# One expert unit's products reordered, its snapshots given a buffer of their own, and the second expert weights moved by 640 bytes

## The diff under test

Three things are changed. First, `b11_last` moves to the bytes that `a_sb` held in the gated layer (tiles 16 and 17 of `acc` come to lie there later), so it no longer shares bytes with `snap`; ACT's wait for the raw T1 is gone, and ACT takes snapshot 0 between its two copies of the last block, as soon as A11·B11 is done. Second, the first unit's products on TensorE go A11, A12, S2, S1, S3 in place of A11, S2, A12, S1, S3. Third, `pg` is put ahead of `u2` and padded from 576 to 640 bytes, so `u2` goes from byte 211456 to 212096, which is 128 past a multiple of 512; `sums` and `snap` move along by 640 bytes.

```diff
     EX = SM + 1408
-    u2 = at("u2", [P, 2, 2, DM], F32R, EX)
-    sums = at("sums", [P, 4, 2, P], F32, EX + 8192)
-    snap = at("snap", [P, 3, TB], F32, EX + 12288)
-    b11_last = at("b11_last", [P, 2, TB], F32, EX + 12288)
-    pg = at("pg", [P, NT, NG // 2], F32, EX + 16896)
+    pg = at("pg", [P, NT, NG // 2], F32, EX)
+    U2 = EX + 640
+    u2 = at("u2", [P, 2, 2, DM], F32R, U2)
+    sums = at("sums", [P, 4, 2, P], F32, U2 + 8192)
+    snap = at("snap", [P, 3, TB], F32, U2 + 12288)
+    b11_last = at("b11_last", [P, 2, TB], F32, WA + 32768)
...
                 nc.scalar.activation(spare(NPB - 1, T3), b_kv[:, :, 0:TB], ACT.Copy).then_inc(b12_copied, 1)
+                act.wait_ge(prod[A11], 1)
+                snapshot(0, X_BANK[0])
                 nc.scalar.activation(xy[HI][:, i, 2:4, :], b_ring_both[:, :, 0:TB], ACT.Copy).then_inc(b22_hi, 1)
...
-            act.wait_ge(t_raw, 4 * (NPB - 1) + 1)
-            slot(0, 0, behind=False)
+            act.wait_ge(prod[S2], 1)
+            snapshot(1, X_BANK[0])
+            act.wait_ge(c11_ready, 1)
+            relu_hi(B11, 0, 0, Y_BANK)
             t_hi_part(NPB - 1, T1, 1)
...
-            slot(0, 0, 0, 0, behind=False)
+            def first_unit():
+
+                for form in (A11, A12, S1, S2, S3):
+                    pe.wait_ge(form_ready[form], 1)
+                product(A11, B11, 0, X_BANK[0], True)
+                product(A12, B21, 0, Y_BANK, True)
+                pe.wait_ge(t_ready[T2 - T1], 1)
+                pe.wait_ge(snapped[0], 1)
+                product(S2, T2, 0, X_BANK[0], False)
+                pe.wait_ge(t_ready[T1 - T1], 1)
+                product(S1, T1, 0, Z_BANK, True)
+                pe.wait_ge(t_ready[T3 - T1], 1)
+                pe.wait_ge(snapped[1], 1)
+                product(S3, T3, 0, X_BANK[0], False)
+
+            first_unit()
             pe.wait_ge(b22_split, 1)
```

## The computation

```python
# attention, linear form: B=4, H=8, S=576, D=64
q_s = softmax(q, over D);  k_s = softmax(k, over S)
kv  = einsum('bhsd,bhse->bhde', k_s, v)
x   = einsum('bhsd,bhde->bhse', q_s, kv)      # reshaped to 2304 tokens x 512
# gated layer, F = 1024
y   = (((x @ w1) * (x @ w2)) @ w3) @ w_out    # 2304 x 512
# four experts, weighted by normalised probabilities p
out = sum_e p[:, e] * (relu(y @ W1[e]) @ W2[e])   # W1: 512x1024, W2: 1024x512
```

## The kernel as it stood

| | us |
|---|---|
| median of 3 runs | 1209.46 |
| lowest, highest of them | 1208.45, 1213.02 |
| the profiled execution | 1208.86 |
| its span, first to last instruction | 1207.1 |
| TensorE busy | 1172.3 (97%) |
| TensorE weight loads busy | 1069.2 (89%) |
| DVE busy | 611.3 (51%) |
| ACT busy | 295.4 (24%) |
| POOL busy | 297.5 (25%) |

### Profiler output for the unedited kernel

One profiled execution on the slowest core, in us unless ns is written; L12 is line 12 of the kernel. 1 busy time (PEld: TensorE's weight loads), 2 busy tenths in 40 slices (PEclk: granted clock), 3 DMA queues, 4 the chain that ended last, 5 costly groups with the idle time before them and its releaser, 6 DMA issues.

```text
span 1207.1 us, 15947 instructions
## 1 busy us (share of the span) xinstructions
PE 1172.3 (97%) x6112; PEld 1069.2 (89%) x6112; DVE 611.3 (51%) x900; ACT 295.4 (24%) x565; POOL 297.5 (25%) x358
## 2 busy tenths in 40 slices
PE   7788999999999989999999999999999999999998
PEld 6676899999999988888888888888888888888887
DVE  5988432121222385555555555555555555555555
ACT  4436531121121232222222211111222222212111
POOL 2334710000000320422322322323223223224210
PEclk9889999999999999999999999999999999999999
DMA  9686320000000000100000101000000000000012
GB/s 261 145 166 137 86 62 1 1 0 0 0 0 0 35 0 1 36 18 17 35 17 17 35 0 35 17 17 35 17 17 35 17 18 35 6 29 32 3 53 105
DMA packets 45453, 46.56 MB, mean 39 GB/s; under 512 B 22640, under 2 KB 36976, under 8 KB 45424
## 3 DMA queue, kind: packets, MB, share of 16 engines
q1 hardware_dynamic: 45424, 46.18, 14.2%
HBM read 41.46 MB, written 4.72 MB: 38 GB/s over the span
## 4 chain that ended last, share of the span: by engine, by line
PE 89%; DVE 5%; DMA 3%; ACT 2%; issue 1%; SPq 0%; DVEq 0%
PE b_ring L1070 9%; PE b_ring L1071 9%; PE b_ring L1069 9%; PE b_w L1069 7%; PE b_w L1070 7%; PE b_w L1071 7%; PE b_kv L1069 5%; PE b_kv L1070 5%; PE b_kv L1071 5%; PE b_w3t L1069 4%; PE b_w3t L1070 4%; PE b_w3t L1071 4%; PE b_kmax L1070 4%; PE b_kmax L1071 4%; PE b_kmax L1069 4%; DMA kb<-in_k 2%
## 5 line engine op out<-in xcount | busy, mean ns | idle before, releaser
L1030 DVE SCALAR_TENSOR_TENSOR acc<-b_ring,pg,acc 128x512 f32<-128x512 f32 x180 | 135.2, 751 | 115.7 <-PE b_ring L1071 115.7
L411 POOL TENSOR_SCALAR uf<-stage 128x256 fp32r<-128x256 f32 x48 | 19.5, 407 | 570.5 <-PE b_kmax L1071 232.7
L1071 PE MATMUL b_ring<-u,hT 128*128 128x512 f32 x384 | 151.8, 395 | 0.0
L1070 PE MATMUL b_ring<-u,hT 128*128 128x512 f32 x384 | 151.7, 395 | 0.0
L1069 PE MATMUL b_ring<-u,hT 128*128 128x512 f32 x384 | 151.7, 395 | 0.0
L614 ACT ACTIVATE hT<-b_w 128x384 fp32r<-128x384 f32 x72 | 35.4, 492 | 457.9 <-DVE b_w L1008 453.7
L1030 DVE SCALAR_TENSOR_TENSOR acc<-b_kv,pg,acc 128x512 f32<-128x512 f32 x90 | 67.6, 751 | 62.7 <-PE b_kv L1071 62.6
L1069 PEld LDWEIGHTS b_ring<-u,hT 128*128 128x128 f32 x384 | 72.1, 188 | 17.5
L1070 PEld LDWEIGHTS b_ring<-u,hT 128*128 128x128 f32 x384 | 72.1, 188 | 17.5
L1071 PEld LDWEIGHTS b_ring<-u,hT 128*128 128x128 f32 x384 | 72.1, 188 | 17.5
L1069 PE MATMUL b_kv<-u,hT 128*128 128x512 f32 x192 | 76.0, 396 | 0.2 <-issue 0.2
(11 more groups left out here) (170 smaller groups left out, 2773.4 us busy)
## 6 DMA issues: line engine op xcount, KB each, us to landing
stage<-in_moe_w SPq DMA_DIRECT2D x40, 512.0 KB, 3.2
qb<-in_q SPq DMA_DIRECT2D x4, 1152.0 KB, 9.5
kb<-in_k SPq DMA_DIRECT2D x4, 1152.0 KB, 9.7
vb<-in_v SPq DMA_DIRECT2D x32, 144.0 KB, 4.1
out<-acc SPq DMA_DIRECT2D x18, 256.0 KB, 2.0
stage<-in_moe_w SPq DMA_DIRECT2D x16, 256.0 KB, 3.2
wraw<-in_moe_w_out SPq DMA_DIRECT2D x4, 512.0 KB, 7.0
pr<-in_moe_domain_probs SPq DMA_DIRECT2D x1, 36.0 KB, 4.2
```

The costliest lines, as they stand in the source:

```text
L411: nc.gpsimd.tensor_scalar(uf[:, form, HI], of, 1.0, 0.0, ALU.mult, ALU.add).then_inc(pool_hi, 1)
L1030: nc.vector.scalar_tensor_tensor(acc[:, tile, :], O_BANK[t % TT], scale, acc[:, tile, :], ALU.mult, ALU.add).then_inc(acc_added, 1)
L1070: nc.tensor.matmul(ps, w_hi_, x_lo_, start=False, stop=False, skip_group_check=onto)
L1071: return nc.tensor.matmul(ps, w_lo_, x_hi_, start=False, stop=stop, skip_group_check=onto)
```

## Expected

TensorE, busy without a gap in the expert stage, was taken to bound the kernel: 1208.86 - 11.5 (pace) - 1.95 (first unit) + 2.15 (clock) = 1197.6 us, with an eight-in-ten range of 1194.5 to 1209.6 us.

## Timing with the edit

Faster: a run takes 0.69% less time than it did.

| | before | changed |
|---|---|---|
| median of 7 runs, us | 1212.47 | 1202.47 |
| lowest, highest | 1208.45, 1214.18 | 1201.55, 1203.5 |
| the profiled execution | 1208.86 | 1203.01 |
| its span | 1207.1 | 1201.2 |

The ratio of the changed kernel to the one before is 0.9931, with a 95% interval of 0.9918 to 0.9944: 0.7% faster, or 8.4 us. The forecast was 1197.6 us, with a range of 1194.5 to 1209.6 us.

A forecast was written before the change was run, and what follows sets the result against it.

The forecast's parts named there:

- The place of the gain: Expert-stage projections: most of the saving, 11.5 us, comes from moving u2; the first unit adds 1.95 us.
- The rival that the address does nothing: Projections: moving u2 leaves their pace unchanged, giving 1209.1 us; chance 0.23.
- the Trainium skill's rule on 16-byte lines: Projections: both places of u2 are read in full 16-byte lines, so the move changes nothing and 11.5 us are lost.
- The rival of a collision: Projections: u2's new place collides with reads of hT in the same class modulo 512, giving 1220.5 us; chance 0.07.
- The term for the pace: Projections: each of 1728 matmuls with u2 moving gets 6.6 ns shorter, saving 11.5 us.
- a rival of its own at 8.3 us: Projections: some 10 of 36 matmuls start unsteadily and keep the old pace, saving 8.3 us, giving 1200.8 us; chance 0.09.
- the reason given for the term: Projections: u2 starts on a multiple of 512 bytes, the others 128 past one, costing 6.6 ns more per matmul.
- The first unit: Start of expert stage: of the 5.24 us wait 1.95 us leave the path, the rest returns as 3.3 and 2.5 us waits.
- The clock: Behind the first unit's new waits: clock falls until some 4.3 us of dense work are done, losing 2.15 us.
- The rival with the clock up: Behind the first unit: A11's product between the waits keeps the clock up, giving 1195.4 us; chance 0.09.
- The sum: Whole kernel: 1208.86 us less 11.5 (pace) and 1.95 (first unit), plus 2.15 (clock), gives 1197.6 us.
- The range by the clock's bounds: Whole kernel: 1195.2 to 1199.5 us around the likeliest case, for clock losses from nothing to about 2.9 us.

The follow-up runs named there:

- e1: Kernel before with only the placement changed (u2 moved by 640 bytes, pg ahead), first unit as before: 1202.87 us, ratio to the kernel before 0.9934.
- e6: Changed kernel with uf, stationary operand of the seven 384-column products, moved by 128 bytes: the seven take 7.40 us against 7.30; projection keeps 8.21 us.
- e3: Kernel before with every SBUF tile moved by 384 bytes, so u2 starts 384 past a multiple of 512: 36 matmuls take 8.40 us.
- e4: Changed kernel with u2 256 past a multiple of 512 (byte 211712), pg behind snap: 36 matmuls take 8.40 us.
- e5: Changed kernel with tiles moved so that hT and u2 both start 256 past a multiple of 512, pg behind snap: 36 matmuls take 8.20 us.
- e9: Changed kernel with u2 384 past a multiple of 512, 256 bytes beyond hT's class, pg behind snap: 36 matmuls take 8.21 us.
- e11: e4 with hT (and stage, ident, small tiles) moved by 128 bytes into u2's class modulo 256, u2 on the same byte: 36 matmuls take 8.19 us.
- e2: Changed kernel with u2 back on byte 211456 and pg behind snap, first unit still reordered: 1211.52 us, ratio to the kernel before 1.0002.
- e8: Changed kernel with ACT, DVE and TensorE reordered at the start of the expert stage: 1196.43 us, ratio to the kernel before 0.9881.
- e10: Changed kernel with u2 160 past a multiple of 512, 32 bytes beyond hT's class, pg behind snap: 36 matmuls take 8.40 us.
- e7: Changed kernel with u2 192 past a multiple of 512, 64 bytes beyond hT's class, pg behind snap: 36 matmuls take 8.25 us.

## Review

### Why the prediction was right, and where it was not

**The place of the gain** was right. The rival that the address does nothing fell with e1. What the prediction drew from the Trainium skill's rule on 16-byte lines ("SBUF — State Buffer", "Specifications (TRN2)"), that the move changes nothing, fell with it: both places are read in full lines, yet 36 matmuls take 8.40 us on one and 8.20 on the other. The runs say nothing against the rule itself. The rival of a collision fell too, in the very opposite sense: the pace is best where the weights and the moving operand start alike.

**The term for the pace** was too large. Forecast were 6.6 ns for each of 1728 matmuls, 11.5 us; measured were 0.20 us in each of 48 projections, 9.6 us. The difference is the unsteady start, nine distances of 231 ns in each projection. I had seen it in the earlier trace rows, priced it as a rival of its own at 8.3 us, and given it a chance of 0.09 on the argument that kinds of matmul follow each other at their own steady pace. That was read from a kernel in which the projection never reached a steady 226.7 ns. From the first projection to the end the trace has 749.4 - 740.4 = 9.0 us, 0.6 us less than 9.6. They are paid in the products behind each projection. The seven products took, in the kernel before:

```profile
702.15 0.34 PE L1069 MATMUL b_w<-xy_hi,uf 128*128 128x384 f32 x1
...
709.44 0.40 PE L1069 MATMUL b_kv<-u,hT 128*128 128x512 f32 x1
```

That is 7.29 us, against 7.30 in the changed kernel (shown with e6). Added up, the 47 such stretches take 342.7 us before and 343.4 in the changed kernel, 0.7 us more, and the excess lies in the first of the seven products, 1.066 us instead of 1.048 (medians). So 0.02 us of each projection's gain is lost right behind it.

**The step that failed is the reason given for the term.** The prediction said that `u2` was the odd one because its start was a multiple of 512 while all others stood 128 past one. e3 and e4 refute that; e5, e9 and e11 put in its place that moving and stationary operand start in the same class modulo 256. Both rules single out the same tile in the kernel before, since every other pair of operands of a three-matmul product there shared one class. That the number came out nearly right is luck in this respect: the new place satisfied both rules, while a place 256 past a multiple of 512, also off the multiple, gained nothing (e4).

**The first unit** went as written: no wait inside it, 3.38 us and 2.12 us behind it (forecast 3.3 and 2.5), A22 11.27 us after A11's last matmul (forecast 11.3), 1.98 us won (forecast 1.95).

**The clock** fell, as forecast, and 4.9 us ran at half rate, a loss of 2.45 us (forecast 4.3 and 2.15). The rival with the clock up had a strict reading of the Trainium skill behind it ("TensorE: Matmul & The Clock Gate", "What's actually happening"), which has the clock go cold after an idle window. Here a product of 1.0 us between waits of 3.38 and 2.12 us did not keep the clock up. e2 confirms that the first unit and the clock together are worth nothing: 1.0002.

**The sum, redone.** 1208.86 - 9.0 (first projection to the end) + 0.3 (A11's last matmul to the first projection, 16.50 to 16.77) = 1200.1 us. The profiled execution had 1203.01, since its A11 ended 2.9 us later in the span than that of the kernel before, by the stages ahead, whose code the change doesn't touch. The kernel before has the same spread, and its median over seven runs is 1212.47 us and not the 1209.46 of the first three; the prediction stood on an execution from the lower part of its runs. The ratio, which does not rest on that one execution, gives 8.4 us; the forecast, against its own execution, was 11.3.

**Two slips in the prediction** changed nothing in the forecast. The range by the clock's bounds, 1195.2 to 1199.5 us, should be 1195.4 to 1198.3 (0 and 2.9 us in place of 2.15). And the earlier trace rows show two falls of the clock behind fuller stretches, not three.

### What to carry to other kernels

Where a stream of matmuls is bound by TensorE, compare the distance between starts of each kind with its columns over the clock. A kind that stands out by some nanoseconds (here 20.0 ns over its columns against 13.4) may be an allocation matter. For fp32r operands such as these, let the moving and the stationary tile start at the same place modulo 256 bytes; here 64 bytes of padding did it. A stall that is removed is worth only what the next waits leave, and the two waits of 3.38 and 2.12 us with 1.0 us of work between them saw the clock fall as the single one of 5.24 us did. Put the work of ACT and DVE in order for the whole stretch (e8), and not for the one wait that the profile shows.

### What the runs showed of the hardware

Three-matmul fp32r products with 512 moving and 128 stationary columns took, for 36 of them:

| start of moving less start of stationary operand, modulo 256 | us | runs |
|---|---|---|
| 0 | 8.20, 8.21, 8.20, 8.21, 8.20, 8.21, 8.19 | changed, e1, e5, e6, e8, e9, e11 |
| 32 | 8.40 | e10 |
| 64 | 8.25 | e7 |
| 128 | 8.40 | before, e2, e3, e4 |

The pattern of the distances differs too (medians over the units, from the traces): at 128 bytes they alternate between 229 and 238 ns from the first matmul to the last, at 32 they repeat every four (231, 235, 233, 234), at 64 every three (226, 229, 232), and at 0 they settle at 227 after the first nine. What in the reading of the two operands does this isn't known. Nothing was tried at 96, 160, 192 or 224 bytes or at distances that are not multiples of 32, with other dtypes, or with fewer stationary columns. Also open is why the first nine or so 512-column matmuls behind another kind are unsteady (231 ns) at equal classes.
